# A Fourier mixer ahead of two feed-forward blocks: first transform per two channels on row halves, second transform ahead of a mixing of three real products

### What does this kernel compute?

```python
batch, seq, dim = 2, 3008, 256                 # float32 throughout

def _attn_ref(x, w_r, w_i, b_r, b_i):
    X = np.fft.rfft(x, axis=1)
    Xr, Xi = X.real, X.imag
    Yr = Xr @ w_r - Xi @ w_i + b_r
    Yi = Xr @ w_i + Xi @ w_r + b_i
    lam = 0.01
    Yr = np.sign(Yr) * np.maximum(np.abs(Yr) - lam, 0.0)
    Yi = np.sign(Yi) * np.maximum(np.abs(Yi) - lam, 0.0)
    return np.fft.irfft(Yr + 1j * Yi, n=seq, axis=1)

x = _attn_ref(...).reshape(6016, 256)
h = x @ moe_w_in;   x = (h * np.cos(h)) @ moe_w_out                  # d_ff 2048
h = x @ moe2_w_in;  out = (h * clip(h + 3, 0, 6) / 6) @ moe2_w_out   # d_ff 2048
```

### Which lines change?

x is no longer folded. The first transform takes 47 rows as they are, batch 0 on partitions 0 to 46 and batch 1 on partitions 64 to 110; the stationary operand is x for two channels and all 64 n2 (128 columns), the moving one the table of 48 columns. That is 256 products, in 16 rounds, each evacuated by ScalarE for one batch and VectorE for the other. The step's order is turned round: the second transform comes first, in plain fp32, with 64 rows per product, the two channels' row halves in turn (8 products of 128 columns). Its result for 128 frequencies and 256 channels is read by ScalarE and VectorE, and the mixing then has three real products instead of four: (Xr + Xi) w_r, Xi (-(w_r + w_i)) and Xr (w_i - w_r), each in three rounded parts (18 instructions of 256 columns). `idft2` runs on 64 rows per product, 12 instructions of 256 columns, with one of its tables multiplied by a sign for each step. The table `db`, loaded and rounded for each step before, is replaced by `f`, loaded once. Evacuation and threshold change with it.

```diff
 N1, N2 = 47, 64
 K1 = (N1 + 1) // 2
 DC = DIM // P
-BC = BATCH * DC
...
+ROWS = N1 + 1
 IDLE_PASSES = 7
+ROUNDS, RCH = 16, P // 16
+X_RANGES = ((0, 1), (1, 2), (2, 4), (4, 7), (7, 10), (10, 13), (13, 15), (15, 16))
+F_SPLIT, F_PARTS = 19, ((0, 2), (2, 10), (10, 19), (19, 24))
...
+        def f_of(slot, c, part):
+            t, at = (f1, slot) if slot < F_SPLIT else (f2, slot - F_SPLIT)
+            return t[c * N2:(c + 1) * N2, 0:at + 2:at + 1, part, :]
+        def f_part(slot):
+            return [first <= slot < last for first, last in F_PARTS].index(True)
...
         def y_of(t, i):
+            return t[:, i, :, :]
+        def u_of(b, t):
+            return u[:, b, :, :, t * RCH:(t + 1) * RCH].rearrange("p k r n -> p (k r) n")
+        def u_bank(b, t):
+            return bank[:, 2 * (t % 4) + b, 0:RCH * 2 * K1].rearrange("p (n q) -> p q n", q=2 * K1)
+        def pa_bank(i):
+            return 7 if i % 2 else 2
+        def pb_bank(i):
+            return 6 if i % 2 else 3
...
-            def dft1(i, j, odds):
...
+            def dft1(t):
+                for n in range(RCH):
+                    for b in range(BATCH):
+                        rows = slice(b * N2, b * N2 + N1)
+                        mm = pe.matmul(bank[:, 2 * (t % 4) + b, n * 2 * K1:(n + 1) * 2 * K1],
+                                       xt[rows, t, n, :, :].rearrange("p c n -> p (c n)"), c1s[rows, :],
+                                       start=True, stop=True)
+                        if n == RCH - 1:
+                            mm.then_inc(dft1_done[b], 1)
+            for t in range(ROUNDS):
+                for i, (first, last) in enumerate(X_RANGES):
+                    if t == first:
+                        pe.wait_ge(x_in[i], 2 * 16)
+                if t >= 4:
+                    pe.wait_ge(u_act, t - 3)
+                    pe.wait_ge(u_dve, t - 3)
+                dft1(t)
+            def dft2(i):
+                b, k = mixing(i)
+                pe.wait_ge(f_in[f_part(2 * k + 1)], 16)
+                if i >= 1:
+                    pe.wait_ge(sx_ready, i)
+                    pe.wait_ge(xrl_ready, i)
+                for e in range(2):
+                    for part in range(2):
+                        for c in range(DC):
+                            o = bank[:, c, 0:4 * N2].rearrange("p (q e k) -> p e q k", q=2, e=2)[:, e, :, :]
+                            mm = pe.matmul(o, u[c * N2:(c + 1) * N2, b, 2 * k + e, part, :], f_of(2 * k + e, c, part),
+                                           start=(part == 0), stop=(part == 1))
+                            if e == 1 and part == 1:
+                                mm.then_inc(dft2_done, 1)
             def mix(i):
-                par, first = i % 2, i == 0
...
+                par = i % 2
+                pe.wait_ge(sxh_ready, i + 1)
                 if i >= 2:
-                    pe.wait_ge(ab_ready, 2 * (i - 1))
...
+                    pe.wait_ge(pa_taken, i - 1)
+                o = bank[:, pa_bank(i), 0:DIM]
+                for c in range(DC):
+                    pe.matmul(o, sxh[par][:, c, :], wh[:, 0, c, :], start=(c == 0), stop=False)
+                    pe.matmul(o, sxh[par][:, c, :], wl[:, 0, c, :], start=False, stop=False)
+                pe.wait_ge(sxl_ready, i + 1)
+                for c in range(DC):
+                    mm = pe.matmul(o, sxl[par][:, c, :], wh[:, 0, c, :], start=False, stop=(c == DC - 1))
+                mm.then_inc(pa_done, 1)
+                pe.wait_ge(xrh_ready, i + 1)
+                pe.wait_ge(xrl_ready, i + 1)
+                if i >= 2:
+                    pe.wait_ge(z_ready, i - 1)
+                for part, w, q in ((0, 2, 1), (1, 1, 0)):
+                    o = bank[:, pb_bank(i), part * DIM:(part + 1) * DIM]
                     for c in range(DC):
-                        pe.matmul(o, uh[par][:, e, c, :], wmh[:, c, :], start=(c == 0), stop=False)
...
+                        pe.matmul(o, xrh[par][:, c, q, :], wh[:, w, c, :], start=(c == 0), stop=False)
+                        pe.matmul(o, xrh[par][:, c, q, :], wl[:, w, c, :], start=False, stop=False)
                     for c in range(DC):
-                        mm = pe.matmul(o, ul[par][:, e, c, :], wmh[:, c, :], start=False,
...
+                        mm = pe.matmul(o, xrl[par][:, c, q, :], wh[:, w, c, :], start=False, stop=(c == DC - 1))
+                mm.then_inc(mixed, 1)
             def idft2(i):
                 par = i % 2
                 if i == 0:
-                    pe.wait_ge(im_ready, 1)
+                    pe.wait_ge(rt_ready, 1)
+                pe.wait_ge(it_ready, i + 1)
                 pe.wait_ge(ysh_ready, i + 1)
-                if i >= 2:
...
+                if i >= 1:
+                    pe.wait_ge(v_ready, i)
+                for n, hl in enumerate((0, 1, 0)):
+                    if n == 2:
+                        pe.wait_ge(ysl_ready, i + 1)
+                    for part, table in enumerate((rt, it[par])):
+                        for e in range(2):
+                            rows = slice(e * N2, (e + 1) * N2)
+                            data = y_of(y_lo, i) if n == 2 else ysh[par]
+                            mm = pe.matmul(bank[:, 4 + e, 0:DIM], table[rows, hl, :], data[rows, part, :],
+                                           start=(n == 0 and part == 0), stop=(n == 2 and part == 1))
+                            if n == 2 and part == 1:
+                                mm.then_inc(idft2_done, 1)
...
-            mix(0)
...
+            pe.wait_ge(u_act, ROUNDS)
+            pe.wait_ge(u_dve, ROUNDS)
+            dft2(0)
+            pe.wait_ge(wm_hi, 1)
+            pe.wait_ge(wm_lo, 1)
+            for i in range(MIX):
+                if i + 1 < MIX:
+                    dft2(i + 1)
+                if i >= 2:
+                    idft2(i - 2)
+                mix(i)
+            idft2(LAST - 1)
             pe.wait_ge(c2_in, 16 * 2)
             pe.wait_ge(v_in[0], 16 * KP)
-            for i in range(LAST - 9, LAST - 7):
-                pe.wait_ge(v_out[i % 2], 16 * (i // 2 + 1))
             unit_idft1(0)
-            dft2(LAST)
             unit_idft1(1)
-            idft2(LAST - 1)
-            unit_idft1(2)
-            unit_idft1(3)
+            pe.wait_ge(z_ready, LAST)
+            for i in range(2, 5):
+                unit_idft1(i)
             idft2(LAST)
-            for i in range(4, GROUPS):
+            for i in range(5, GROUPS):
...
-            def copy_u(group, count):
...
+            def copy_u(t):
+                act.wait_ge(dft1_done[0], t + 1)
+                act.activation(u_of(0, t), u_bank(0, t), ACT.Copy).then_inc(u_act, 1)
+            def copy_xr(i):
+                act.wait_ge(dft2_done, DC * (i + 1))
                 if i >= 2:
-                    act.wait_ge(mixed, 2 * (i - 1))
...
+                    act.wait_ge(mixed, i - 1)
+                act.activation(sx[i % 2][:, :, :], bank[:, 0:2, 0:P], ACT.Copy).then_inc(xr_ready, 1)
+            def x_high(i):
+                act.activation(xrh[i % 2][:, :, :, :].rearrange("p c q n -> p c (q n)"), bank[:, 0:2, 0:2 * P],
+                               ACT.Copy).then_inc(xrh_ready, 1)
+            def sx_high(i):
+                act.wait_ge(sx_ready, i + 1)
+                act.activation(sxh[i % 2][:, :, :], sx[i % 2][:, :, :], ACT.Copy).then_inc(sxh_ready, 1)
+            def take_mix_ramp(i):
+                act.wait_ge(z_ready, i + 1)
+                if i >= 2:
+                    act.wait_ge(idft2_done, 2 * (i - 1))
+                act.activation(ramp[i % 2][:, :, :], z[i % 2][:, :, :], ACT.Relu, bias=neg_lam[:, :]).then_inc(ramp_ready, 1)
             def ys_high(i):
                 act.wait_ge(y_ready, i + 1)
-                if i >= 2:
-                    act.wait_ge(idft2_done, i - 1)
-                act.activation(y_row(ysh[i % 2]), y_of(y, i), ACT.Copy).then_inc(ysh_ready, 1)
+                act.activation(ysh[i % 2][:, :, :], y_of(y, i), ACT.Copy).then_inc(ysh_ready, 1)
+            def copy_v(i):
+                act.wait_ge(idft2_done, 2 * (i + 1))
+                act.activation(y_of(y, i), bank[:, 4:6, 0:DIM], ACT.Copy).then_inc(v_ready, 1)
             def weights_hi(first, halves=1):
                 act.wait_ge(w1_in[first // 2], 16)
                 at = slice(first * HALF_CH, (first + halves) * HALF_CH)
                 act.activation(w1h[:, at], w1f[:, at], ACT.Copy).then_inc(w_hi, halves)
-            act.wait_ge(u_act, BC * (NG - 2) + 2 * DC)
...
+            for t in range(ROUNDS):
+                copy_u(t)
+                if t == 11:
+                    act.wait_ge(wm_diff, 1)
+                    act.wait_ge(wm_sum, 1)
+                    act.activation(wh[:, :, :, :].rearrange("p w c n -> p (w c n)"),
+                                   wraw[:, 1:4, :, :].rearrange("p w c n -> p (w c n)"), ACT.Copy).then_inc(wm_hi, 1)
+            copy_xr(0)
+            x_high(0)
+            sx_high(0)
```

(108 more changed lines are left out.)

382 lines of the change are left out of this document (85 added, 297 removed).

### What did one profiled run look like?

How to read it: one execution, slowest core, us unless ns; L and a number is a source line. 1 busy time by engine, 2 the same in 40 slices (tenths; PEclk the granted TensorE clock), 3 DMA queues, 4 the chain that set the end, 5 groups by cost and what they waited for, 6 DMA issues and landing times.

```text
span 1138.3 us, 16265 instructions
## 1 busy us (share of the span) xinstructions
PE 1133.1 (100%) x5350; PEld 960.6 (84%) x5350; DVE 808.3 (71%) x1122; ACT 874.6 (77%) x1457; POOL 787.4 (69%) x644
## 2 busy tenths in 40 slices
PE   9999999999999999999999999999999999999998
PEld 9888899888888888888888888888888888888898
DVE  7777756888888888888888887755555556555544
ACT  5777777778889888888889888767667677676665
POOL 0677687877868768768668999857557558557554
PEclk9999999999999999999999999999999999999999
DMA  9476465010020020020021210100200200200100
GB/s 353 131 218 183 149 203 196 15 55 2 1 74 1 1 75 1 1 75 1 21 73 56 90 60 1 38 37 1 71 4 1 75 1 1 70 1 1 38 1 33
DMA packets 44829, 68.47 MB, mean 60 GB/s; under 512 B 3513, under 2 KB 26777, under 8 KB 44746
## 3 DMA queue, kind: packets, MB, share of 16 engines
q1 hardware_dynamic: 44602, 67.31, 17.6%
q10 hardware_dynamic: 144, 0.12, 0.0%
HBM read 43.04 MB, written 24.48 MB: 59 GB/s over the span
## 4 chain that ended last, share of the span: by engine, by line
PE 99%; DMA 1%; DVE 0%; SPq 0%; issue 0%
PE banks L766 42%; PE banks L744 36%; PE banks L702 3%; PE banks L722 3%; PE banks L673 2%; PE banks L616 2%; PE banks L621 2%; PE banks L617 2%; PE banks L576 2%; PE banks L640 1%; PE banks L637 1%; DMA xb<-in_x 1%; PE banks L643 0%; PE banks L655 0%; PE banks L656 0%; PE banks L658 0%
## 5 line engine op out<-in xcount | busy, mean ns | idle before, releaser
L1626 POOL TENSOR_TENSOR gb_lo<-gb,gbh 128x512 fp32r<-128x512 f32 (+1 forms) x352 | 467.1, 1338 | 262.0 <-ACT gbh L1123 259.4
L1123 ACT ACTIVATE gbh<-gb 128x512 fp32r<-128x512 f32 (+1 forms) x352 | 218.8, 621 | 72.4 <-DVE gb L1364 59.2
L766 PE MATMUL banks<-gb_lo,w1h 128*128 128x512 f32 (+1 forms) x704 | 272.8, 387 | 0.0
L766 PE MATMUL banks<-gbh,w1h 128*128 128x512 f32 (+1 forms) x704 | 272.7, 387 | 0.0
L766 PE MATMUL banks<-gbh,w_lo 128*128 128x512 f32 (+1 forms) x704 | 272.7, 387 | 0.0
L1364 DVE SCALAR_TENSOR_TENSOR gb<-gb,banks 128x512 f32<-128x512 f32 (+1 forms) x144 | 97.0, 674 | 134.3 <-ACT gb L1116 134.3
L766 PEld LDWEIGHTS banks<-gb_lo,w1h 128*128 128x128 f32 x704 | 132.2, 188 | 25.9
L766 PEld LDWEIGHTS banks<-gbh,w_lo 128*128 128x128 f32 x704 | 132.2, 188 | 25.8
L766 PEld LDWEIGHTS banks<-gbh,w1h 128*128 128x128 f32 x704 | 132.2, 188 | 25.6
L1110 ACT ACTIVATE gb<-gb,half_pi 128x512 f32<-128x512 f32 x160 | 115.2, 720 | 33.8 <-DVE gb L1351 33.2
L744 PE MATMUL banks<-th,sh 128*128 128x512 f32 (+1 forms) x352 | 136.6, 388 | 0.0
(11 more groups left out here) (133 smaller groups left out, 2151.1 us busy)
## 6 DMA issues: line engine op xcount, KB each, us to landing
t<-x_spill SPq DMA_DIRECT2D x20, 512.0 KB, 4.8
w<-in_w_ff SPq DMA_DIRECT2D x32, 256.0 KB, 3.7
v<-y_spill SPq DMA_DIRECT2D x24, 260.0 KB
dbs<-in_db SPq DMA_DIRECT2D x24, 256.0 KB, 2.7
y_spill<-y SPq DMA_DIRECT2D x24, 256.0 KB, 2.3
xb<-in_x SPq DMA_DIRECT2D x11, 512.0 KB, 9.4
x_spill<-yt SPq DMA_DIRECT2D x10, 512.0 KB, 3.3
out_y<-yt SPq DMA_DIRECT2D x10, 512.0 KB, 3.1
```

Source lines behind the costliest of these rows:

```text
L766: mm = pe.matmul(bank[:, y_bank(tile) + c, 0:w], wt[:, at:at + P], a[:, 0:w], start=(p == 0 and e == 0 and n == 0), stop=(p == PAIRS - 1 a ...
L1123: act.activation(gbh[n % RING_H][:, 0:w], gb[n % RING_G][:, 0:w], ACT.Copy).then_inc(b_gh, 1)
L1626: pool.tensor_tensor(gbl[n % RING_G][:, 0:w], gb[n % RING_G][:, 0:w], gbh[n % RING_H][:, 0:w].bitcast(fp32), ALU.subtract).then_inc(b_gl, 1)
```

### How fast was the old version?

| | |
|---|---|
| median of 3 runs | 1140.34 us (1140.28 to 1142.4) |
| span of the profiled execution | 1138.3 us |
| TensorE, matmul busy | 1133.1 us, 100% of the span, 5350 instructions |
| TensorE, weight load busy | 960.6 us, 84% |
| VectorE busy | 808.3 us, 71% |
| ScalarE busy | 874.6 us, 77% |
| GpSimd busy | 787.4 us, 69% |
| granted clock of TensorE | full in all 40 slices |
| DMA | 68.47 MB, 60 GB/s in the mean |

### What was expected?

TensorE was taken to bound the kernel up to the feed-forward part, VectorE and ScalarE the changed loop. First transform +12, loop -12, chain +4, end -2 gave +2, plus 1 us for switches: about 1143 us, 8 in 10 between 1132 and 1178.

### Did it help?

The kernel now needs 2.0% more time.

The changed kernel takes 1163.16 us (median of 4 runs, 1162.79 to 1164.46), the kernel before 1140.57 us: a ratio of 1.0198 with a 95% interval of 1.0184 to 1.0212, so 22.6 us slower. The profiled execution spans 1162.7 us against 1138.3 us.

What follows compares the result with a forecast made beforehand.

Steps and rivals of the forecast that it cites:

- Halves mostly overlap, at about 0.07 us a piece, 12 us more than before: First transform: 512 pieces on two row halves that mostly overlap take 36 us, 12 us more than before.
- If they do not overlap at all, about 1190 us: Slow case: first transform adds 33 us, TensorE's mixing step grows to 5.5 us; no separate chance given.
- VectorE and ScalarE set the loop's pace, 4.3 us, giving back 12 us: Mixing loop: their program-order cycle takes 4.3 us against TensorE's 3.84 us; 24 steps give back 12 us.
- 1 us for them in the whole kernel: Mixing loop: switching between half and full rows twice a step adds 1 us to the total.
- +4 us for the new chain ahead of the mixing, -2 us at the end: Serial chain before first mixing adds some 4 us; five units filling TensorE's 3 us wait behind the last return 2 us.
- -9 us behind the first transform: After the first transform: loop -12 us, new chain +4 us, end -2 us and row switches +1 us together.

Runs made afterwards that it cites:

- filler in the gap: Joint first transform, x in sixteen transfers, plus eleven products of the table with itself between first transform and first mixing; 1135.48 us, ratio 0.9953 to the kernel before.

### Why the prediction came out on the right side, and what it missed

The prediction was 1143 us, slower, with a range of 1132 to 1178 us; measured are 1163.16 us. The side and the range were right, the size of the loss was not (22.6 us, where about 3 were forecast), and the cause behind most of it was not among those that the prediction weighed. That the time fell inside the range is luck: the range was wide for the question whether two halves of the array overlap, and the answer to that was yes.

Some words first. The first transform's products are plain fp32, and TensorE runs each as two instructions, called pieces here: 208 before, 512 after. The idle products are products of zeros ahead of the stage, seven in both kernels.

- **The main cause is TensorE's clock.** The new first transform multiplies 47 rows by 48 columns on each row half, and while it does so TensorE stands at 1.2 GHz. The kernel before had 2.4 GHz by 5.3 us and kept it; the changed one gets it at 72 us, when the full-height products of the mixing have begun. The stage takes 56.0 us, 0.108 us for each of 512 pieces, against 24.2 us in the kernel before. With twelve idle products in place of seven, which raised the clock to full for a while, the same pieces stood 0.054 us apart (37 in 2 us), and the granted clock fell to 0.50 at 9.0 us within unbroken work.
- **What the half clock costs: about 18 us.** By the distance of the pieces alone the first transform would be 28 us shorter at full clock (512 x 0.054), but it couldn't have ended before x was there. The last of x landed at about 45.3 us; with one more round of 32 pieces the stage would have ended near 47 us in place of 61.2, 14 us earlier. In the first two steps behind it half clock costs 3.6 us (10.4 us from the second transform of step 0 to that of step 2, where it is 6.8 us at full clock). That makes about 18 of the 24.4 us by which the two profiled executions differ. The rest is the slower arrival of x, less what the loop gives back: an end of the stage at 47 us is still 18 us later than before, and what follows it is 11.5 us shorter at full clock. By this estimate the changed kernel would be some 6 us slower than the one before at full clock too.
- **"Halves mostly overlap, at about 0.07 us a piece, 12 us more than before": the mis-sized term.** It measured +32 us. The halves do overlap: with the products of one half put behind those of the other the stage took 84 us instead of 56. The prediction took the fastest level of the clock for granted and asked only whether the halves overlap. The page "TensorE: Matmul & The Clock Gate" of the Trainium skill says in Part 1 that the throttled state is the default and that activity releases it, and in Part 3 that weight loads overlap with matmuls of other row groups. This trace agrees with the second. With the first it agrees only for the kernel before, which without any idle products began at half clock and had full clock 4.7 us after its first piece; in the changed kernel TensorE worked for 41 us without a pause and stayed at 1.2 GHz, and there the measurement decides. A clock that might not rise would have been a rival worth a chance of its own.
- **"If they do not overlap at all, about 1190 us".** The loss has the size of a case in between, but for another reason; what counted was the clock, and the distance of 0.108 us looked like loads in turn only by chance.
- **"VectorE and ScalarE set the loop's pace, 4.3 us, giving back 12 us".** The loop measured 4.15 us a step and gives back 16 us. The pacing engine was wrong: with 0.65 us of work in each step moved from VectorE to ScalarE a variant of the kernel took 1135.74 us against 1135.79 us without, and TensorE was busy for 83.92 of 84 us of the loop. Its 32 slots of 0.12 us and 0.3 us more make the step. The 0.3 us are what is left over, put down to the switches between half and full rows; at one of them 0.11 us are seen. The prediction had 1 us for them in the whole kernel; they would be 24 x 0.3 = 7 us.
- **"+4 us for the new chain ahead of the mixing, -2 us at the end".** Together with loop and switches the prediction had -9 us behind the first transform; measured are 128.0 to 120.1 us, -7.9 us, and without the 3.6 us of half clock it would be -11.5 us. At full clock the wait from the last piece of the first transform to the first mixing is 5.2 us (34.6 to 39.8 us, with filler in the gap). The -2 us rest on a misreading: the chain of waits left TensorE for 3 us near 142 us, but TensorE had other work there (3.88 of the 4 us from 142 to 146 us), so next to nothing could come back.
- **Transfers were left out of the sum.** x on 48 partitions at a time came in at 150 to 190 GB/s up to 25 us, where the kernel before had 380 to 410. At half clock that cost TensorE one wait of 0.7 us within the stage. At full clock it is the next limit: x was there at 45.3 us, and the 512 pieces need only 28 us. In the run with twelve idle products TensorE waited 1.0 and 1.7 us for x although it was at full clock only up to 9.0 us.
- **The clock put right.** With both batches in one full-height product (94 rows, 96 columns, 256 pieces), x on 96 partitions in sixteen transfers, and twelve idle products ahead, the first transform took 28.7 us at full clock, and the kernel 1135.79 us, 0.9956 of the kernel before (0.994 to 0.9973). That changes the products and the transfers as well as the clock, so its gain of 27 us over the changed kernel is not the clock's alone. The closer pair is this one: with the same products but x in eight transfers, one wait of 1.0 us stood in the first transform, the granted clock fell to 0.50 at 16 us, and the kernel took 1158.75 us, 23 us more, though all of x had landed before 35 us.

What stays open: which property of the small products lets the clock fall was not separated. On the same 47 rows, 48 columns lost it after 2.9 us of unbroken work, and 144 columns held it for two bursts of 4.2 us with a wait of 0.8 us between them. It is open too why a wait of 1.0 us was enough to lose it in one run and one of 0.8 us was not in another.

### What carries over to other kernels?

Before a stage is rebuilt from small products, ask whether they keep TensorE's clock: compare the distance of a known product shape, not the printed clock, at the start and behind the stage. A stage that holds the clock should also be fed without a gap (a wait of 1.0 us went with 23 us of loss here), so cut the first transfers as small as the work they feed, and spread them over many partitions (230 to 285 GB/s for 96 here, 150 to 190 for 48). Overlapping row halves save no time if the same work can fill the full height in half as many products: 256 pieces of 0.112 us equal 512 pieces of 0.055 us, and they need neither the switches between half and full rows nor so many instructions.

### What did the runs show of the hardware that was not expected?

- Products that held the clock did not raise it. On row halves with 144 columns full clock lasted through 4.2 us of work, a wait of 0.8 us and 4.2 us more; begun at half clock, the same work, 62 us long, did not raise it. Full-height products of 94x96 held it for 28.7 us and, once it was lost, did not raise it in 37 us; those of 120x120 raised it 4.7 us after their start.
- The rate of the transfers of x rose with the number of partitions (only 94 against 96 was changed by itself): 94 partitions 54 to 73 GB/s with a tenth of the DMA engines' time used, 48 partitions 150 to 190 GB/s and 96 partitions 230 to 285 GB/s with all engines busy, 128 partitions 380 to 410 GB/s in the kernel before.
- A plain fp32 piece with 128 stationary columns took 0.111 to 0.113 us on full rows with 96 as with 120 moving columns, and 0.054 to 0.0575 us on alternating row halves, with 48 as with 128 columns, at full clock in both cases.
